# Soft mixture of experts behind windowed attention: the last batch's softmax over tokens in two groups

## What was changed

Each tile's logits go into a running maximum `partmax` (four copies of the 32 slots, never reset) as soon as they are there, in place of one reduction and one copy for each batch. The spreading matmul takes the maximum's column itself, broadcast, against the identity, in place of ones against a diagonal. `gmax` holds new and old maximum in alternating columns. The last batch becomes two groups: its first four tiles, and the last tile alone, with PSUM banks of their own for maxima and sums. The end of the unit loop is written out on each engine: output and routing of tile 18 come before the last two attends, tile 19's normalisation is cut in two halves around the last maximum, and the filler matmuls are fewer and in other places.

```diff
-            for m in range(LAST):                      # LAST = UNITS + 9
+            for m in range(UNITS):                     # VectorE
...
-    def slot_part(b): tensor_reduce(partmax[:, 0, :], logits of 5 tiles, max); tensor_copy(partmax[:, 1:, :], ...)
...
+            def keep_max(n):
+                R = rows_of(n)
+                dve.wait_ge(logit_done, n + 1)
+                wait(dve, part_step, n)
+                dve.tensor_tensor(partmax[0:R, :, :], partmax[0:R, :, :], logits[0:R, n, :].unsqueeze(1)
+                                  .broadcast_to([R, QUADS, SLOTS]), ALU.max).then_inc(part_step, 1)
+
+            def slot_max(g):
+                dve.wait_ge(cmax_turned, g + 1)
+                new, old = g % 2, 1 - g % 2
+                dve.tensor_reduce(gmax[:, 0, new:new + 1], max_bank(g)[:, 0:P], AX.X, ALU.max).then_inc(gmax_ready, 1)
+                dve.wait_ge(gmax_ready, g + 1)
+                wait(dve, acc_done, g - 1)
+                dve.tensor_tensor(gmax[:, 1, new:new + 1], gmax[:, 0, old:old + 1], gmax[:, 0, new:new + 1],
+                                  ALU.subtract)
...
+            invert(NT - 2)
+            route(NT - 2)
+            keep_max(NT - 2)
+            normalise(NT - 2)
+            invert(NT - 1)
+            slot_max(BATCHES - 1)
+            slot_shift(BATCHES - 1)
+            route(NT - 1)
+            keep_max(NT - 1)
+            normalise(NT - 1, 0, KC // 2)
+            slot_max(BATCHES)
+            normalise(NT - 1, KC // 2, KC // 2)
+            slot_shift(BATCHES)
+            slot_sum(BATCHES - 1)
+            slot_sum(BATCHES)
...
-                pe.matmul(ps_col[:, 0:SLOTS], one[:, :].broadcast_to([P, P]), gdiag[:, :], start=True, stop=True)\
-                  .then_inc(cmax_spread, 1)
+                pe.matmul(max_bank(g)[:, 0:SLOTS], gmax[:, 0, g % 2:g % 2 + 1].broadcast_to([P, P]),
+                          ident[:, 0:SLOTS], start=True, stop=True).then_inc(cmax_spread, 1)
...
+                if m == UNITS:                         # TensorE, in front of attend(m - 2)
+                    turn_o(NT - 2)
+                    route(NT - 2)
...
+            attend(UNITS - 1)
+            turn_max(BATCHES - 1)
+            spread_max(BATCHES - 1)
+            route(NT - 1)
+            turn_o(NT - 1)
+            sum_slots(BATCHES - 1)
+            turn_max(BATCHES)
+            occupy(2, bank[4])
+            spread_max(BATCHES)
+            occupy(3, bank[4])
+            sum_slots(BATCHES)
...
+            copy_out(NT - 1)                           # ScalarE
+            for g in (BATCHES - 1, BATCHES):
+                soften(g)
```

More of the change, by code:

```diff
@@ L45, in layer_program @@
     UH = HEADS // 2
-    LAST = UNITS + 9
+    GROUPS = BATCHES + 1
     RING = 11
@@ L87, in layer_program @@
     partmax = place("partmax", [P, QUADS, SLOTS], early + 61248)
-    gdiag = place("gdiag", [P, SLOTS], early + 59264)
     phi2 = place("phi_pairs", [P, PAIRS, 2 * SLOTS], early + 59392)
@@ L93, in layer_program @@
     rinv = place("rinv", [P, 2, HEADS], early + 61088)
-    gmax = place("gmax", [P, 4], early + 61152)
+    gmax = place("gmax", [P, 2, 2], early + 61152)
     far = place("far", [P, 1], early + 61184)
-    one = place("one", [P, 1], early + 61216)
     tail = early + 2 * SLOT
@@ L153, in layer_program @@
         norm_step, normed = sem("norm_step"), sem("normed")
+        part_step = sem("part_step")
         route_step, logit_done = sem("route_step"), sem("logit_done")
[L155 to L158, removed]
+        cmax_turned, gmax_ready, cmax_spread = sem("cmax_turned"), sem("gmax_ready"), sem("cmax_spread")
+        shifted, softened, scaled = sem("shifted"), sem("softened"), sem("scaled")
         slots_summed, acc_done = sem("slots_summed"), sem("acc_done")
@@ L205, in batch_at, with group, soft_at, max_bank @@
             b, off = divmod(m - lag, 2 * TILES)
-            return b if off == 0 and 0 <= b < BATCHES else None
-        PART_AT, CMAX_AT, GMAX_AT, SPREAD_AT, SHIFT_AT, SOFT_AT, SUM_AT, ACC_AT = 13, 14, 15, 16, 16, 17, 18, 18
+            return b if off == 0 and 0 <= b < BATCHES - 1 else None
+        CMAX_AT, GMAX_AT, SPREAD_AT, SHIFT_AT, SOFT_AT, SUM_AT, ACC_AT = 14, 15, 16, 16, 17, 18, 18
+        def group(g):
+            return (TILES * g, TILES - (g == BATCHES - 1)) if g < BATCHES else (NT - 1, 1)
+        def soft_at(g):
+            first = group(g)[0] % TILES
+            return slice(first, first + group(g)[1])
+        def max_bank(g):
+            return ps_col if g < BATCHES - 1 else bank[2 * (g - BATCHES + 1)][:, 0:P + 1]
+        def sum_bank(g):
+            return ps_col if g < BATCHES - 1 else bank[2 * (g - BATCHES + 1) + 1][:, 0:P + 1]
         def slot_of(n):
@@ L273, in load_piece @@
                     if n == RING and i == 1:
-                        sp.wait_ge(slots_summed, BATCHES)
+                        sp.wait_ge(slots_summed, GROUPS)
                         sp.wait_ge(o_turned, NT)
@@ L345, in _ @@
             pool.memset(phi2[:, :, :], 0.0).then_inc(phi_zeroed, 1)
-            pool.memset(one[:, :], 1.0).then_inc(consts, 1)
+            pool.memset(partmax[:, :, :], EMPTY).then_inc(consts, 1)
             pool.memset(x_held[:, :, :, P:P + 1], 1.0).then_inc(consts, 1)
@@ L349, in _ @@
                 pool.memset(logits[:, TILES * b + TILES - 1, :], EMPTY).then_inc(consts, 1)
-            pool.memset(gmax[:, 1:2], EMPTY).then_inc(consts, 1)
+            pool.memset(gmax[:, 0, 1:2], EMPTY).then_inc(consts, 1)
             pool.memset(acc[:, :], 0.0).then_inc(consts, 1)
@@ L369, in _ @@
                 keep(m)
-            pool.wait_ge(slots_summed, BATCHES)
+            pool.wait_ge(slots_summed, GROUPS)
             pool.memset(slot_m[:, :], 0.0).then_inc(late_zeroed, 1)
@@ L422, in exps, with soften @@
                                    accum_out=rsum[0:R, n % 4, half * UH + h:half * UH + h + 1]).then_inc(exped, 1)
[L424 to L427, removed]
+            def soften(g):
+                act.wait_ge(shifted, g + 1)
+                act.activation(soft[:, soft_at(g), :], soft[:, soft_at(g), :], ACT.Exp).then_inc(softened, 1)
+                act.activation(gmax[:, 1, g % 2:g % 2 + 1], gmax[:, 1, g % 2:g % 2 + 1], ACT.Exp).then_inc(scaled, 1)
             for n in range(2):
@@ L433, in _ @@
             turn_k(0)
-            for m in range(LAST):
-                if m % 2 == 0 and 0 <= m // 2 - 2 < NT:
+            for m in range(UNITS + 1):
+                if m % 2 == 0 and m >= 4:
                     copy_out(m // 2 - 2)
@@ L548, in invert, with normalise @@
                 dve.wait_ge(norm_step, 2 * n + 2)
-            def normalise(n):
+            def normalise(n, first=0, count=KC):
                 R = rows_of(n)
@@ L554, in normalise @@
                 dve.wait_ge(o_turned, n + 1)
-                dve.tensor_tensor(x_held[0:R, n % XRING, :, 0:P].rearrange("p c (g d) -> p c g d", d=HD),
-                                  ps_a[0:R, :].rearrange("p (c g d) -> p c g d", g=2, d=HD),
+                of = slice(first, first + count)
+                dve.tensor_tensor(x_held[0:R, n % XRING, of, 0:P].rearrange("p c (g d) -> p c g d", d=HD),
+                                  ps_a[0:R, :].rearrange("p (c g d) -> p c g d", g=2, d=HD)[:, of],
                                   rinv[0:R, 1, :].rearrange("p (c g) -> p c g", g=2).unsqueeze(3)
-                                  .broadcast_to([R, KC, 2, HD]), ALU.mult).then_inc(normed, 1)
+                                  .broadcast_to([R, KC, 2, HD])[:, of], ALU.mult).then_inc(normed, 1)
             def route(n):
@@ L568, in route @@
                    .then_inc(logit_done, 1)
[L570 to L597, removed]
-                                  ALU.subtract).then_inc(shifted, 1)
[L600 to L606, removed]
@@ new lines, in slot_shift, with slot_sum @@
+            def slot_shift(g):
+                first, tiles = group(g)
+                dve.wait_ge(cmax_spread, g + 1)
+                wait(dve, slots_summed, min(g, BATCHES - 1))
+                dve.tensor_tensor(soft[:, soft_at(g), :], logits[:, first:first + tiles, :],
+                                  max_bank(g)[:, 0:SLOTS].unsqueeze(1).broadcast_to([P, tiles, SLOTS]),
+                                  ALU.subtract).then_inc(shifted, 1)
+            def slot_sum(g):
+                dve.wait_ge(slots_summed, g + 1)
+                dve.wait_ge(scaled, g + 1)
+                wait(dve, acc_done, g)
+                dve.scalar_tensor_tensor(out=acc[:, :], in0=acc[:, :], scalar=gmax[:, 1, g % 2:g % 2 + 1],
+                                         in1=sum_bank(g), op0=ALU.mult, op1=ALU.add).then_inc(acc_done, 1)
@@ L609, in _ @@
+            for m in range(UNITS):
                 if batch_at(m, GMAX_AT) is not None:
                     slot_max(batch_at(m, GMAX_AT))
-                if m < UNITS:
-                    merge(m)
-                    mask(m)
+                merge(m)
```

(63 more changed lines are left out.)

## The computation

```python
# attention: 4 batches, 8 heads, 576 tokens, head size 64, causal window of 128, bias by distance
attn = softmax(where(mask, q @ k.T / 8 + bias, -1e9));  x = attn @ v      # x becomes [2304, 512]
# soft mixture of experts: 8 experts of 4 slots each
logits = x @ phi                                   # [2304, 32]
d = exp(logits - logits.max(0)); d /= d.sum(0) + 1e-9      # softmax over tokens
slot_input = d.T @ x                               # [32, 512]
h = maximum(slot_input[e] @ w1[e], 0); slot_out[e] = h @ w2[e]
c = exp(logits - logits.max(1)); c /= c.sum(1) + 1e-9      # softmax over slots
x = c @ slot_out
# gated layer
h = x @ w_in;  out = (h * clip(h + 3, 0, 6) / 6) @ w_out
```

## Where the time went without the edit

| | us |
|---|---|
| median of 3 runs (range) | 435.21 (434.94 to 436.25) |
| the profiled execution | 436.03, span 434.3 |
| TensorE matmul busy | 422.4 (97%) |
| VectorE busy | 232.5 (54%) |
| ScalarE busy | 212.1 (49%) |
| GpSimd busy | 69.9 (16%) |
| chain of waits, by engine | PE 88%, DVE 5%, ACT 4%, issue 2%, DMA 1% |
| granted TensorE clock, mean | 1.0 |

### One profiled run, no edit

The page is one execution under the profiler, slowest core; times in us unless marked ns, Lnnn a source line. Parts: engine busy times, 40 slices in busy tenths (PEclk is TensorE's granted clock), DMA queues, the critical chain, the costliest instruction groups (busy, mean ns, idle before and its releaser), DMA issues.

```text
span 434.3 us, 9701 instructions
## 1 busy us (share of the span) xinstructions
PE 422.4 (97%) x3507; PEld 342.5 (79%) x3507; DVE 232.5 (54%) x700; ACT 212.1 (49%) x600; POOL 69.9 (16%) x112
## 2 busy tenths in 40 slices
PE   7899999999999999999999999999999999999996
PEld 7688788888888886635777888888888888888885
DVE  3557696677669666323454544444534435444442
ACT  3778776878677731001755344343444343343431
POOL 1233133222213310200865000000000000000000
PEclk9999999999999999999999999999999999999999
DMA  9958998899798489999900101010100101010101
GB/s 176 221 161 263 238 249 221 231 261 226 206 240 248 134 282 326 381 388 398 357 5 1 48 2 48 0 48 0 48 0 4 44 0 48 0 48 0 49 2 48
DMA packets 75492, 61.37 MB, mean 141 GB/s; under 512 B 57792, under 2 KB 57792, under 8 KB 75456
## 3 DMA queue, kind: packets, MB, share of 16 engines
q1 hardware_dynamic: 73376, 60.37, 46.1%
q10 hardware_dynamic: 2080, 0.52, 0.7%
HBM read 56.16 MB, written 4.72 MB: 140 GB/s over the span
## 4 chain that ended last, share of the span: by engine, by line
PE 88%; DVE 5%; ACT 4%; issue 2%; DMA 1%; POOL 0%; DVEq 0%
PE probs_turned L1046 23%; PE out_turned L1046 22%; PE scores L809 7%; PE probs_turned L818 4%; PE out_turned L834 4%; PE scores L1028 4%; PE scores L983 3%; PE routes L865 3%; PE scores L963 3%; PE out_turned L838 3%; PE turns L849 2%; PE turns L792 2%; ACT probs L420 2%; PE turns L782 2%; PE scores L775 2%
## 5 line engine op out<-in xcount | busy, mean ns | idle before, releaser
L727 DVE SCALAR_TENSOR_TENSOR g<-u,scores 128x512 f32<-128x512 f32 x72 | 49.6, 689 | 106.7 <-ACT u L463 106.7
L468 ACT ACTIVATE g_hi<-g 128x512 fp32r<-128x512 f32 x72 | 45.5, 632 | 114.6 <-PE out_turned L1046 113.8
L420 ACT ACTIVATE probs<-probs,rowmin 128x128 f32<-128x128 f32 (+1 forms) x160 | 62.0, 391 | 6.4 <-DVE rowmin L536 6.3
L1046 PE MATMUL probs_turned<-w_out_hi,g_hi 128*128 128x512 f32 x144 | 57.3, 398 | 1.5 <-ACT g_hi L468 1.2
L1046 PE MATMUL probs_turned<-w_out_lo,g_hi 128*128 128x512 f32 x144 | 56.9, 395 | 0.0
L1046 PE MATMUL probs_turned<-w_out_hi,g_lo 128*128 128x512 f32 x144 | 56.1, 390 | 0.0
L1046 PE MATMUL out_turned<-w_out_hi,g_lo 128*128 128x512 f32 x144 | 56.1, 390 | 0.0
L1046 PE MATMUL out_turned<-w_out_hi,g_hi 128*128 128x512 f32 x144 | 56.1, 390 | 0.0
L1046 PE MATMUL out_turned<-w_out_lo,g_hi 128*128 128x512 f32 x144 | 56.1, 389 | 0.0
L733 DVE TENSOR_TENSOR g_lo<-g,g_hi 128x512 fp32r<-128x512 f32 x72 | 50.7, 705 | 2.8 <-ACT g_hi L468 2.8
L463 ACT ACTIVATE u<-scores 128x512 f32<-128x512 f32 x72 | 41.9, 581 | 2.1 <-PE scores L1028 2.1
(11 more groups left out here) (141 smaller groups left out, 652.8 us busy)
## 6 DMA issues: line engine op xcount, KB each, us to landing
weight_ring<-in_moe_w_dram SPq DMA_DIRECT2D x30, 1024.0 KB, 7.2
out_dram<-y SPq DMA_DIRECT2D x18, 256.0 KB, 2.0
q_in<-in_q_dram SPq DMA_DIRECT2D x16, 256.0 KB, 4.2
v_in<-in_v_dram SPq DMA_DIRECT2D x16, 256.0 KB, 3.9
weight_ring<-in_moe_w_in_dram SPq DMA_DIRECT2D x8, 512.0 KB, 12.3
weight_ring<-in_moe_w_out_dram SPq DMA_DIRECT2D x4, 1024.0 KB, 15.7
k_in<-in_k_dram SPq DMA_DIRECT2D x14, 256.0 KB, 4.5
weight_extra<-in_moe_w_dram SPq DMA_DIRECT2D x2, 1024.0 KB, 8.3
```

Source lines behind the costliest of these rows:

```text
L420: act.activation(probs[0:R, m % 2, h, :], probs[0:R, m % 2, h, :], ACT.Exp, bias=rowmin[0:R, m % 2, h:h + 1], scale=-1.0, accum_out=rsum[0 ...
L468: act.activation(g_hi[:, p % 2, :], g_sb[:, p % 4, :], ACT.Copy).then_inc(ghi_ready, 1)
L727: dve.scalar_tensor_tensor(out=g_sb[:, p % 4, :], in0=u_sb[:, p % 2, :], scalar=6.0, in1=bank[p % 4], op0=ALU.min, op1=ALU.mult).then_inc( ...
L1046: ins = pe.matmul(bank[4 + kk][:, :], g[:, p % 2, cols], w[:, c, :], start=(p == 0 and i == 0 and a == 0), stop=(p == FPAIRS - 1 and i == ...
```

## On the chip

About level: a run takes 0.42% less time than it did.

The changed kernel takes 433.83 us (median of 15, 432.47 to 434.54) against 435.23 us (median of 15, 434.66 to 436.25); the ratio is 0.9958, with a 95% interval of 0.9949 to 0.9967. That is 1.4 us by the medians and 1.8 us by the ratio. The profiled execution took 433.98 us with a span of 432.2 us; the profile before shows an execution of 436.03 us, 0.8 us above its median, so that the two spans (434.3 and 432.2 us) differ by 2.1 us and not by 1.4.

The account below looks back on a forecast made before the run. TensorE was taken as busy at the batch ends, where waits pass to VectorE, and in the tail, with weight transfers near their limit from 176 to 216 us. 0.9 + 2.7 - 0.4 = 3.2 us gave 432.0 us, range 430.7 to 433.9.

Parts of the forecast that it names:

- the tail: Between attention and experts: four tiles summed while VectorE routes the last, tile 18's output ahead of the last attends; 2.7 us gained.
- the ends of the batches: End of each of the first three batches: one running maximum replaces the maximum over five tiles, about 0.3 us less each, 0.9 us.
- weight transfers: Near their limit from 176 to 216 us; filling the dip at 168 to 172 gives some 2 us; 0.4 us taken off.
- forecast 0.7: In the tail: tile 18's output ahead of the last two attends starts the last tile's routing about 0.7 us earlier.
- forecast 4.6: In the tail: from the last tile's routing to the end of the sum 4.6 us, before 6.7, ending near 165.2.
- a remote way to a slower kernel: First experts: TensorE granted 1.2 GHz; half of them at that clock costs about 7 us, giving 439 us; slower: chance 0.05.
- the added operation falls mostly into idle time: After every other tile, the running maximum falls mostly into VectorE's idle time; no cost was entered in the sum.
- The memset of slot_masked: In the tail, after the summation of all five tiles and ahead of the experts: 0.99 us, said to stay on the path.

## Review

### Why the prediction was right in direction and too high in size

The prediction was faster, 435.2 to 432.0 us, range 430.7 to 433.9. Measured were 433.83 us: faster, and just inside the range's upper edge. Of 3.2 us forecast, 1.4 (by the ratio 1.8) came. The forecast added 2.7 us for the tail and 0.9 us for the ends of the batches and took off 0.4 us for weight transfers; the two profiles show 1.41, 0.65 and nothing. The main cause of the shortfall is that TensorE's clock fell in the shortened tail, in 9 of 15 executions; it cost 1.54 us of the tail. A second cost waited behind it: as soon as the clock was kept, VectorE and GpSimd hindered each other 40 us later for 0.9 us. With both removed, and the change itself untouched, the kernel takes 432.19 us, 3.0 us less than before. That this is near the 3.2 us forecast is in part luck: with the clock kept the tail gave 2.95 us and not 2.7, the ends of the batches less than forecast, and the transfers cost nothing by themselves.

- **The tail, put at 2.7 us.** The tail is the stretch between attention and the experts, in which the last batch's softmax over tokens is done. The work moved as forecast. From the turning of the last attention probabilities to the first expert matmul there were 14.27 us before and, with the clock kept by three filler calls, 11.32: 2.95 us gained. In the profiled execution of the changed kernel it was 12.86 us, 1.41 gained. With the clock kept the steps came out as forecast too: the last tile's routing began 0.62 us earlier, counted from that turning (forecast 0.7), and from there to the end of the sum it took 4.4 us (forecast 4.6, before 6.7).
- **The clock, seen only as a remote way to a slower kernel (7 us, chance 0.05).** This is the step that failed: the sum held no term for the clock, and the way it was imagined, a slow clock through the experts, is not what came. Between 160 and 164 us, in the tail itself, the granted clock was 0.57, so most of that stretch ran at 1.2 GHz, and 32 summing matmuls took 1.77 us against 1.02 with the clock kept. It cost 1.54 us of tail. The event was not rare: 9 of 15 executions show a mean clock of 0.996, which is what the fall in the profiled one amounts to, and have a median of 433.98 us; the other six have 432.81 us. The kernel before had a mean of 0.995 or 0.996 in 3 of the 43 executions that ran beside the experiments. In front of the fall TensorE had light work and idle gaps: 0.29 us ahead of tile 18's output and 0.45 us ahead of the spread maximum. Fillers (two calls whose result nobody reads) in the second gap alone kept the clock in all six executions, 432.82 us; which of the light work in front the clock answers to is not shown beyond that. The reverse holds too: the kernel before without its fillers in the tail was granted 0.61, 0.50 and 0.50 in three windows of 4 us and took 437.61 us, 2.4 us more for less work. The Trainium skill, TensorE: Matmul & The Clock Gate, "What's actually happening", says that the clock is throttled by default and activity releases it; these runs agree in that fillers kept the clock and their absence lost it, with 2.53 us for 40 matmuls at the lower clock and 1.42 at the higher. It also says that the observation behind it is free-running and does not start with the kernel, so that the moment of a change varies; that 9 of 15 executions were hit fits this, but no run here shows the mechanism.
- **The weight transfers, from which 0.4 us were taken off.** They did fill the dip (383 GB/s in place of 284 from 168 to 172 us), and w_out, the weights of the last projection, arrived 1.2 us earlier while the experts began 2.1 us earlier. That alone cost nothing: from the first expert to the first projection it took 43.17 us before and 43.14 after. What it did was to leave GpSimd's splits of w_out, which follow the transfer, under VectorE's first `g_lo`, the subtraction that TensorE's first projection waits for. As soon as the clock was kept, `g_lo` took 1.60 us in place of 0.69 and the stretch 44.07 us. With GpSimd's third split held back until `g_lo` was done it was 43.15 us, and the time fell from 432.95 to 432.19 us. So the sign and the place were right, the mechanism was not: contention of two engines, not a transfer that ends late. It would also explain why the six executions of the changed kernel that kept their clock gained no more than 2.4 us; none of them was profiled, so this is argued and not shown. The Trainium skill, SBUF — State Buffer, "SBUF: two separate sides", says that a VectorE operation with two SBUF inputs and a GpSimd operation that reads SBUF exclude each other for a whole instruction. `g_lo` is of that kind, and its extra 0.91 us lies below one split (1.27 us), so the trace agrees; the VectorE operation ahead of it, with one input in PSUM, took 0.69 us in the middle of the splits.
- **The ends of the batches, put at 0.9 us.** The three batches from the second on became 0.17, 0.32 and 0.16 us shorter, 0.65 us in all, where three times 0.3 was forecast. The middle one may be less: in another profile of the same attention code before the change that batch was 0.18 us shorter. The maximum left the chain at the batch's end as thought; but the statement that the added operation falls mostly into idle time was too kind. The chain now crosses VectorE ahead of the next batch's first unit, right behind a running maximum. Alone in the old kernel, the running maximum gave 434.20 us, 1.0 us faster, 0.54 us of it in the batches and 0.39 in the tail.
- **Where the tail's gain came from.** The order and the split into two groups are worth much together and less apart. With both, and the clock kept, the tail took 11.32 us. With tile 18's output and routing put behind the last attends again it grew to 13.66 us and the time to 434.76 us; with one group and the new order it was 12.30 us. The old kernel with the running maximum alone, which has one group and the old order (and the old spreading and fillers), took 13.88 us. So the split gives 0.98 us with the new order and little without it, and the order 2.34 us with two groups and about 1.6 with one. I had counted the order only as a last routing that starts 0.7 us earlier. What I had missed is VectorE: with the new order its work on tile 18 runs beside the last attends, and without it that work, from 159.55 to 162.17 us, stands in the chain ahead of the first group's maximum. In time, the split is worth 1.0 us (433.22 against 432.19 us, GpSimd's split held back in both).
- **The memset of slot_masked.** It was said to stay on the path, and did so once the clock was kept. Taking it away gave 0.12 us of tail until the fillers behind it were cut as well; both together gave 0.33 us, and 431.54 us, the best time. The memset alone is not seen in the time (432.55 against 432.19 us).

### What to carry to other kernels

When a chain that ran behind fillers is shortened, ask again which gaps the fillers covered: here the clock followed what TensorE had to do, and 0.45 us of useless matmuls in a wait that exists anyway were worth about 1 us. Before counting a gain of one engine, look at what is tied to something else, here to a transfer, and will now be met at another moment; one semaphore that moved an uncritical operation out of the way gave 0.8 us. And issue first what another engine is waiting for: tile 18's matmuls ahead of the last attends let VectorE work beside them, and without this order the split that the change is named for gave some 0.2 us of tail, with it 1.0.

### What the runs showed of the hardware that was not expected

- The lower clock can be a matter of chance in an unchanged program: 9 of 15 executions had it, 1.2 us apart from the others by their medians (their ranges overlap, 432.51 to 434.54 and 432.47 to 434.04 us). A single profile shows one of two cases.
- The same VectorE subtraction of 128x512 elements took 0.69 us with GpSimd idle and 1.41 and 1.60 us with GpSimd splitting, and in both ended about 0.55 us after the split beside it. A GpSimd split next to it took 1.70 us in place of 1.27. So the two took turns more than they shared.
- A gain can hide behind a second cost of its own size: one and two groups took 432.90 and 432.95 us, while their tails differed by 0.98 us.
